# Gated attention, soft mixture and product layer on one core: carried products as four quadrant tiles, and another order on VectorE and TensorE

**Profiler page.** The page is one execution under the profiler, slowest core; times in us unless marked ns, Lnnn a source line. Parts: engine busy times, 40 slices in busy tenths (PEclk is TensorE's granted clock), DMA queues, the critical chain, the costliest instruction groups (busy, mean ns, idle before and its releaser), DMA issues.

```text
span 265.2 us, 7937 instructions
## 1 busy us (share of the span) xinstructions
PE 242.5 (91%) x3256; PEld 201.2 (76%) x3256; DVE 182.6 (69%) x459; ACT 111.9 (42%) x201; POOL 68.1 (26%) x98
## 2 busy tenths in 40 slices
PE   0357999899999999998999989999999999999995
PEld 0336998789989899887589345765677779999995
DVE  7982888688887988798277223647998856554450
ACT  4554265567584837543160023634600024344431
POOL 8322134344243517196203213310000000000000
PEclk9999999999999999999999999999999999999999
DMA  4957889886998868205999999940000002222222
GB/s 114 344 187 237 297 284 338 294 291 206 322 311 296 298 206 270 76 2 154 416 425 418 423 413 463 381 181 0 2 0 0 0 2 74 99 77 99 77 100 75
DMA packets 16675, 54.72 MB, mean 206 GB/s; under 512 B 3232, under 2 KB 6720, under 8 KB 15488
## 3 DMA queue, kind: packets, MB, share of 16 engines
q1 hardware_dynamic: 15440, 52.26, 54.4%
q10 hardware_dynamic: 1200, 1.97, 2.2%
HBM read 49.99 MB, written 4.23 MB: 204 GB/s over the span
## 4 chain that ended last, share of the span: by engine, by line
PE 80%; DVE 14%; issue 2%; ACT 2%; DMA 1%; POOL 0%; SPq 0%; DVEq 0%; POOLq 0%
PE ps L1012 68%; PE ps L1228 4%; PE ps L1102 3%; DVE attn L779 2%; PE ps L1108 2%; DVE attn L762 2%; DVE attn L791 1%; PE ps L1234 1%; DMA xTreg<-ig 1%; ACT freg L638 1%; DVE attn L792 1%; DVE xTreg L735 1%; DVE xTreg L733 1%; DVE xTreg L722 1%; DVE xTreg L727 1%
## 5 line engine op out<-in xcount | busy, mean ns | idle before, releaser
L1012 PE MATMUL ps<-attn 128*64 128x41 f32 (+3 forms) x2016 | 88.7, 248 | 3.2 <-POOL attn L519 1.5
L1012 PEld LDWEIGHTS ps<-attn 128*64 128x64 f32 (+1 forms) x2016 | 80.6, 136 | 10.9 <-DVE attn L762 4.3
L519 POOL TENSOR_TENSOR attn<-attn 128x160 f32<-128x160 f32 x48 | 24.8, 537 | 59.9 <-issue 46.2
L779 DVE SCALAR_TENSOR_TENSOR attn<-attn,small,ps 128x41 f32<-128x41 f32 x176 | 31.3, 249 | 2.2 <-PE ps L1012 2.1
L621 ACT ACTIVATE attn<-ps 128x512 f32<-128x512 f32 x24 | 14.3, 597 | 39.2 <-PE ps L1012 39.1
L1012 PE MATMUL ps<-Whr,Phr 128*128 128x320 f32 x96 | 30.0, 313 | 0.0
L1012 PE MATMUL ps<-Whr,Plr 128*128 128x320 f32 x96 | 29.7, 309 | 0.0
L1012 PE MATMUL ps<-Wlr,Phr 128*128 128x320 f32 x96 | 29.7, 309 | 0.0
L1012 PE MATMUL ps<-woreg,tlow 128*128 128x320 f32 x96 | 26.3, 433 | 0.0
L1012 PEld LDWEIGHTS ps<-woreg,tlow 128*128 128x128 f32 x96 | 18.1, 190 | 7.8 <-issue 0.5
L981 DVE TENSOR_TENSOR Plr<-tail,Phr 128x512 fp32r<-128x512 f32 x20 | 13.8, 690 | 13.0 <-ACT Phr L687 13.0
(11 more groups left out here) (166 smaller groups left out, 358.1 us busy)
## 6 DMA issues: line engine op xcount, KB each, us to landing
attn<-kk SPq DMA_DIRECT2D x24, 580.0 KB, 5.0
front<-w SPq DMA_DIRECT2D x10, 512.0 KB, 6.1
tail<-w SPq DMA_DIRECT2D x10, 512.0 KB, 8.5
xTreg<-w SPq DMA_DIRECT2D x4, 1280.0 KB, 13.8
xreg<-og SPq DMA_DIRECT2D x4, 960.0 KB, 8.2
xreg<-w SPq DMA_DIRECT2D x3, 1280.0 KB, 11.9
front<-wab SPq DMA_DIRECT2D x1, 3840.0 KB, 15.6
out<-tlow SPq DMA_DIRECT2D x24, 160.0 KB, 1.8
```

Source lines behind the costliest of these rows:

```text
L519: last = g.tensor_tensor(ksb[n % 2][:, c, 0:HU * D].rearrange("r (h e) -> r h e", h=HU), knb[n % NK][:, c], last_col[:, c].unsqueeze(2).to ...
L779: last = v.scalar_tensor_tensor(out=C[:, cc + 1, p], in0=C[:, cc, p], scalar=dcy[:, 2 * u + p, cc:cc + 1], in1=pUv[:, p, c, 0:VW], op0=ALU ...
L1012: return t_.matmul(o_, l_, r_, start=start, stop=stop)
```

**Old kernel.**

- median of three runs: 267.43 us (266.8 to 272.53)
- profiled execution, its own time: 267.02 us
- profiled execution, its span: 265.2 us
- PE busy in the span: 242.5 us (91%)
- DVE, ACT, POOL busy: 182.6, 111.9, 68.1 us
- 60 to 80 us: PE, PEld, DVE, ACT, POOL busy: 19.95, 18.37, 17.12, 13.82, 8.25 us
- 60 to 80 us: granted clock, DMA share: 1.00, 0.87
- idle of PEld ahead of L1012, ended by L762, whole window 20 to 125 us: 4.3 us in 14 waits
- one denominator on DVE (L797 to L799), 75.26 to 76.16 us: 0.20, 0.33, 0.30 us

**Task.**

```python
# q, k, v, o_gate: (4, 8, 768, 40); i_gate, f_gate: (4, 8, 768)
for t in range(S):
    m_new = np.maximum(f_gate[:, :, t] + m, i_gate[:, :, t])
    f_stab = np.exp(f_gate[:, :, t] + m - m_new)
    i_stab = np.exp(i_gate[:, :, t] - m_new)
    m = m_new
    C = f_stab * C + i_stab * outer(vt, kt)          # (B, H, 40, 40)
    n = f_stab * n + i_stab * kt
    h_tilde = C @ qt
    denom = np.maximum(np.abs(n @ qt), 1.0)
    y[:, :, t] = sigmoid(o_gate[:, :, t]) * h_tilde / denom
...
x = y as (3072, 320)
# a soft mixture with 32 slots and 8 experts (320 -> 1024 -> 320), then
out = ((x @ w_a) * (x @ w_b)) @ w_out                # 320 -> 1536 -> 320
```

**Modification.**

- The heads are put in another order in the inputs, so that the carried product of a head uses 40 rows of one half of the partitions in place of all 128 (with zeros). Four such products stand on the four quadrants of the array, and their results lie in two PSUM banks. The exponents get one bank in place of two.
- VectorE makes the weights of block n+1 ahead of the gather of block n. TensorE's order becomes inner(n), scores(n+1), carried(n), turn, updates(n+1), exponents(n+2).
- A key row is 4608 bytes long in place of 4640: the ones of the value columns are no longer loaded but set once by GpSimd, and ScalarE's copies leave them alone.
- The output gates are loaded in halves, and their tanh and its scaling stand in different blocks. The product of gate and output moves from VectorE (L805) to GpSimd for the units 0 to 5.
- Queries are loaded one block later on ScalarE's queue (behind the block's other work), and the first weights of the experts are loaded a little earlier.

```diff
@@ TensorE
             def exponents(n):
-                if n >= 2:
-                    pe.wait_ge(e_sb, n - 1)
+                if n >= 1:
+                    pe.wait_ge(e_sb, n)
...
             def carried(n):
                     for p in range(2):
-                        for hp in range(2):
-                            last = mm(pXv[64 * hp:64 * hp + 64, p, c, 0:VW], qb[n % NQ][:, hp, p, c * L:(c + 1) * L], Cb[u % 2][:, blk * CB + c, p])
+                        for r in range(2):
+                            hp, rows = r ^ p, slice(64 * r, 64 * r + D)
+                            last = mm(pXv[64 * hp:64 * hp + 64, p, c, 0:VW], qb[n % NQ][rows, r, p, c * L:(c + 1) * L], Cb[u % 2][rows, blk * CB + c, p])
...
             for n in range(NB):
                 inner(n)
-                carried(n)
                 if n + 1 < NB:
                     scores(n + 1)
+                carried(n)
+                if n >= 5 and n % 2:
+                    turn(n - 5)
+                    turn(n - 4)
+                if n + 1 < NB:
                     updates(n + 1)
                 if n + 2 < NB:
                     exponents(n + 2)
-                if n >= 5 and n % 2:
-                    turn(n - 5)
-                    turn(n - 4)
@@ VectorE
             for n in range(NB - 1):
+                weights(n + 1)
                 gather(n)
-                weights(n + 1)
                 state(n + 1)
                 if n >= NB - NBLK:
                     den_last(n)
                 elif n % NBLK == NBLK - 1:
                     denominator(n // NBLK)
-                elif n % NBLK == 0 and 1 <= n // NBLK < NU - 1:
-                    x_out(n // NBLK - 1)
@@ GpSimd
+            def product(u):
+
+                pool.wait_ge(gate_done, u + 1)
+                x = xtok[:, u // 2, :, 80 * (u % 2):80 * (u % 2) + 80].rearrange("r c (p d) -> r p c d", p=2)
+                for p in range(2):
+                    last = g.tensor_tensor(x[:, p], x[:, p], Tb[u % 2][:, p, :, 0:D], ALU.mult)
+                last.then_inc(x_sb, 1)
...
                 if n >= 4 and n % NBLK == 1:
                     gate(n // NBLK - 1)
...
+                if n >= 5 and n % NBLK == 2:
+                    product(n // NBLK - 1)
@@ ScalarE
-                s.activation(Eb[n % 2], psE[n % 2][:], ACT.Exp).then_inc(e_sb, 1)
-                if 2 <= n < NB - 2:
-                    load_upper(n + 2)
+                s.activation(Eb[n % 2], psE[:], ACT.Exp).then_inc(e_sb, 1)
                 spread(n)
                 if n >= 4 and n % NBLK == 1 and n // NBLK + 1 < NU:
+                    half_tanh(n // NBLK + 1)
+                if n >= 4 and n % NBLK == 2 and n // NBLK + 1 < NU:
                     sigmoid(n // NBLK + 1)
                 if n >= 7 and n % 2:
                     xT_evac(n - 7)
                     xT_evac(n - 6)
+                if 1 <= n < NB - 3:
+                    load_upper(n + 3)
@@ PSUM
+        psX = ctx.enter_context(nc.psum_tensor("ps45", [128, 1024], F32))
+        pXv = psX[:, :].rearrange("r (p n) -> r p n", p=2)[:, :, 0:CB * VN].rearrange("r p (c e) -> r p c e", c=CB)
```

More of the change, by code:

```diff
@@ L176, in take @@
             return a - n
[L177 to L183, removed]
+        QW = 2 * CB * L
+        qb = [view(take(2 * QW), 2 * QW).rearrange("r (h p t) -> r h p t", h=2, p=2) for _ in range(NQ)]
+        KT, VD = 2 * HU * D, 2 * HU * D
+        kkb = [view(take(QW + KT + VD), QW + KT + VD) for _ in range(NK)]
+        kb = [x[:, 0:QW].rearrange("r (p t) -> r p t", p=2) for x in kkb]
+        kvb = [x[:, QW:QW + KT + VD] for x in kkb]
+        vdb = [x[:, KT:KT + VD].rearrange("r (m e) -> r m e", e=D) for x in kvb]
+        knb = [x[:, 0:KT].rearrange("r (c h e) -> r c h e", c=2, h=HU) for x in kvb]
         VB = 2 * HU * VW + 8
@@ L251, in build @@
         Wh, Wl = (w[:, :].rearrange("r (k n) -> r k n", k=4) for w in (Whr, Wlr))
-        ps = [ctx.enter_context(nc.psum_tensor(f"ps{i}", [128, 512], F32)) for i in range(8)]
-        psE, psS, psY, psX, psU, psT = ps[0:2], ps[2], ps[4], ps[5], ps[6], [ps[7], ps[3]]
-        pXv, pYv, pUv = (t[:, 0:2 * CB * VN].rearrange("r (p c e) -> r p c e", p=2, c=CB) for t in (psX, psY, psU))
+        psE, psU, psS, psR = (ctx.enter_context(nc.psum_tensor(f"ps{i}", [128, 512], F32)) for i in range(4))
+        psX = ctx.enter_context(nc.psum_tensor("ps45", [128, 1024], F32))
+        psY, psQ = (ctx.enter_context(nc.psum_tensor(f"ps{i}", [128, 512], F32)) for i in (6, 7))
+        psT = [psQ, psR]
+        ps = [psE, psU, psS, psR, psX[:, 0:512], psX[:, 512:1024], psY, psQ]
+        pYv, pUv = (t[:, 0:2 * CB * VN].rearrange("r (p c e) -> r p c e", p=2, c=CB) for t in (psY, psU))
+        pXv = psX[:, :].rearrange("r (p n) -> r p n", p=2)[:, :, 0:CB * VN].rearrange("r p (c e) -> r p c e", c=CB)
         scr_b = nc.dram_tensor("scratch_b", [HEADS, 3, S], BF16).ap()
@@ L422, in load_exponents, with load_og, load_w1 @@
                     sp.dma_start(RE[r][rows], src[:, :, :, par, :]).then_inc(ld_exp[r], 16)
-            sp.wait_ge(zeroed, 4)
+            def load_og(b, part):
+                cols = slice(NC // 2 * part, NC // 2 * part + NC // 2)
+                sp.dma_start(xtok[:, b, cols], og[b, :, cols]).then_inc(ld_og[b], 16)
+            def load_w1(j):
+                cols = slice(j % 5 * F, j % 5 * F + F)
+                sp.dma_start(w1s[j // 5][:, cols], w1[j // 5, :, cols]).then_inc(ld_w1p[j // 5], 16)
+            sp.wait_ge(ld_const, 16)
             for n in range(3):
@@ L427, in _ @@
                 load_lower(n)
-            sp.dma_start(xtok[:, 0], og[0]).then_inc(ld_og[0], 16)
+            for part in range(2):
+                load_og(0, part)
             sp.wait_ge(parts_b, 1)
@@ L437, in _ @@
             load_exponents(1)
-            sp.dma_start(xtok[:, 1], og[1]).then_inc(ld_og[1], 16)
+            for j in range(2):
+                load_w1(j)
+            for part in range(2):
+                load_og(1, part)
             sp.dma_start(phis, phi).then_inc(ld_phi, 16)
@@ L444, in _ @@
                     load_keys(n + 1)
-                if n % NBLK == 2 and n // NBLK + 1 < NU:
+                if n % NBLK == 1 and n // NBLK + 1 < NU:
                     load_exponents(n // NBLK + 1)
[L447 to L452, removed]
+                if n in (5, 7, 11, 13):
+                    load_og(2 + (n - 5) // 6, (n - 5) % 6 // 2)
+                elif n % 2 == 0 and 6 <= n < 22:
+                    load_w1(n // 2 - 1)
             sp.wait_ge(y_ps, NB)
@@ L486, in _ @@
             for r in range(NQ):
-                if r < NV:
-                    g.memset(vb[r][:].rearrange("r a n -> r (a n)"), 0.0)
-                g.memset(qb[r][:].rearrange("r h p t -> r (h p t)"), 0.0).then_inc(zeroed, 1)
+                g.memset(qb[r][:].rearrange("r h p t -> r (h p t)"), 0.0).then_inc(q_zero, 1)
+            for r in range(NV):
+                g.memset(vb[r][:].rearrange("r a n -> r (a n)"), 0.0).then_inc(zeroed, 1)
+            for r in range(NV):
+                pool.wait_ge(zeroed, NV)
+                for par in range(2):
+                    half = vb[r][64 * par:64 * par + 64, par, 0:2 * HU * VW].rearrange("r (m e) -> r m e", e=VW)
+                    g.memset(half[:, :, D:VW], 1.0).then_inc(ones_set, 1)
+            pool.wait_ge(ones_set, 2 * NV)
             for r in range(2):
@@ L584, in spread, with gates, half_tanh @@
                 else:
-                    act.wait_ge(zeroed, n + 1)
+                    act.wait_ge(ones_set, 2 * (n + 1))
                 for par in range(2):
                     rows = slice(64 * par, 64 * par + 64)
-                    s.copy(vb[n % NV][rows, par, 0:VD], vdb[n % NK][rows]).then_inc(v_sb, 1)
+                    s.copy(vb[n % NV][rows, par, 0:2 * HU * VW].rearrange("r (m e) -> r m e", e=VW)[:, :, 0:D], vdb[n % NK][rows]).then_inc(v_sb, 1)
+            act.wait_ge(ld_const, 16)
             load_upper(0)
-            act.wait_ge(ld_const, 16)
             exponent_rows(s.copy, 0).then_inc(rows_done, 1)
+            def gates(u):
+                return xtok[:, u // 2, :, 80 * (u % 2):80 * (u % 2) + 80]
+            def half_tanh(u):
+                act.wait_ge(ld_og[u // 2], 32)
+                x = gates(u)
+                s.activation(x, x, ACT.Tanh, scale=0.5).then_inc(tanh_done, 1)
             def sigmoid(u):
-                act.wait_ge(ld_og[u // 2], 16)
-                x = xtok[:, u // 2, :, 80 * (u % 2):80 * (u % 2) + 80]
-                s.activation(x, x, ACT.Tanh, scale=0.5).then_inc(tanh_done, 1)
                 act.wait_ge(tanh_done, u + 1)
+                x = gates(u)
                 s.activation(x, x, ACT.Copy, scale=0.5, bias=0.5).then_inc(sig_done, 1)
@@ L747, in _ @@
             v_.wait_ge(eG_t, 1)
-            src = psT[0][:, 0:NC * HEADS].rearrange("r (c u h) -> r c u h", c=NC, h=2)
+            src = psT[0][:, 0:NC * HEADS].rearrange("r (c u a p) -> r c u a p", c=NC, a=2, p=2)
```

(24 more changed lines are left out.)

58 lines of the change are left out of this document (30 added, 28 removed).

**Outcome.** New time over old: 1.0068, so slower.

The changed kernel takes 269.13 us (median of four runs, 268.53 to 269.66); the kernel before, run beside it, had a median of 269.52 us over four runs, 266.8, 267.43, 271.61 and 272.53. The upper two of these lie over 1.5% above its fastest run, count as a slow state and are left out of the ratio. Against the other two the ratio is 1.0068, with a 95% interval of 1.0047 to 1.0089: slower by about 1.8 us, where 263 us was forecast. Later, beside 19 other runs of the kernel before (median 267.88 us), the changed kernel came out at 269.02 us and a ratio of 1.0041 (1.0001 to 1.0081), which is 1.1 us and just clear of level. Its profiled execution took 269.14 us, with a span of 267.3 us.

What follows compares the result with a forecast made beforehand. TensorE was taken to bound the attention stage at about 4.05 us a block; a mean block of about 3.85 us saves 0.2 us, times 24 is 4.8 us, nothing added for loads: 263 us, range 257 to 269.

Steps and rivals of the forecast that it cites:

- 0.2 us a block: Attention stage: the mean block gets 0.2 us shorter, times 24 blocks, 4.8 us in all.
- Carried products: TensorE, each attention block: if four quadrants really run side by side, the carried stretch falls from 0.9 to about 0.45 us.
- Blocks without a turn: Attention blocks with no transposes of finished output: they stay at 3.55 us, though TensorE's work could be 3.05 us.
- the ring: TensorE and VectorE: gather(n-1), inner(n), scores(n+1), weights(n+1), gather(n) wait on each other, 3.55 us with 0.25 us drain.
- blocks with one: Attention blocks with a turn, every second one, 1.0 us for the turn: they come to 4.05 us.
- the mean of 3.85 us over 24 blocks: Attention stage: a mean block is about 3.85 us, 0.2 us less than before.
- On GpSimd the product lies off the path: Attention: the product of gate and output, moved from VectorE to GpSimd, holds nothing up; losing it helps VectorE.
- The way to slower that was named: Quadrant products bound by their 32 loads gain nothing, longer ring adds 0.3 us a block: about 274 us; slower 0.09.

**Why the prediction was wrong.**

The prediction said 263 us: quadrants shorten each block's carried products, a longer ring between TensorE and VectorE takes a part of that back, and 0.2 us a block over 24 blocks remains, 4.8 us. The kernel came out at 269.13 us, 0.68% slower than before (0.47 to 0.89%), and in a later series 0.41% (0.01 to 0.81%).

**The main cause.** What the quadrants gave was spent inside the attention by the moves made beside them, the new order above all, and the product on GpSimd, which comes late in that order. With the disturbances of the instruction fetches (told below) removed from both kernels, by moving ten loads behind the attention, the attention takes 99.62 us in the changed kernel and 99.66 us in the old one, from the first update to the logits, in one profile of each. The balance of the change's own work is zero: the new order takes 7.85 us for two regular blocks where the old order with the same quadrants takes 7.69, and in the new order the product on GpSimd comes late. With the old orders of TensorE and VectorE put back alone the kernel takes 265.40 us, 0.9894 of before (0.9813 to 0.9975); with the product put back on VectorE alone, 268.41 us, 0.9999 (0.9958 to 1.0041); with both put back, 265.08 us, 0.9866 (0.9821 to 0.9911). So the order carries most of it, and the product costs something in the new order only. With both put back and full rows as well the kernel takes 267.10 us, 0.9979 (0.9945 to 1.0012): the gain of 265.08 is the quadrants'.

**Carried products: direction right, size off.** The forecast was 0.90 us falling to 0.45 us a block. The stretch measured 0.61 us, and with full rows put back 0.90 again. Besides, the stretch ahead of it grew by 0.10 us (inner from 0.71 to 0.81 in the old order, scores from 0.90 to 1.00 in the new one), so the old order nets 0.23 us in blocks without a turn and 0.18 in those with one. The Trainium skill, "TensorEngine Tiling (Array Packing)", Key Properties, states that a change of the tiling mode drains the engine. By that rule each carried stretch would cost something at its edge; the 0.10 us agree with it, though no run here separates a drain from other costs of the switch.

**Blocks without a turn: the ring was seen and nearly sized; blocks with one: gain and number too high.** The forecast put a block without a turn at 3.55 us, held there by the ring of gather, inner, scores and weights. It takes 3.65 us in the changed kernel, and 3.59 before: a loss of 0.06. TensorE stands before the inner products in each of them (13 waits for the gather in the first profile, 4.2 us) since the weights now go ahead of the gather on VectorE. The 0.10 us that the ring's sum lacks are as much as the scores, one of its terms, grew (0.90 to 1.00 us). All of the forecast gain had thus to come from blocks with a turn, 4.05 us in place of 4.5. They take 4.20 for 4.51, since the carried products gave less, and there are ten in 24 blocks, since none comes in the first five; the mean of 3.85 us over 24 blocks counted every second one. (The mean of the forecast's own 3.55 and 4.05 is 3.80; its 3.85 lies above this, it may be for the blocks with a denominator on VectorE, and by 3.80 the forecast would have been 1.2 us lower still.) In the 22 distances from the scores of block 1 to those of block 23, undisturbed, 9 x 0.31 = 2.8 us are gained and 13 x 0.06 = 0.8 us lost; one irregular block of the old kernel (4.21 us for 3.60) adds 0.6. This regular part is a gain of 2.6 us, about half of the 4.8 us that were forecast.

**"On GpSimd the product lies off the path": false.** A turn needs the product. Of a unit u that is 1, 3 or 5, TensorE turns the first block in its block 3u+4, but the product stands in GpSimd's block 3u+5, behind the scaled keys; at 84 us the transposes stood idle 1.15 us for it. Undisturbed, such a turn block takes 5.10 us for 4.20, three times 0.90 us, and the block ahead of it 3.88 for 3.65, where TensorE waits longer for the gather, which VectorE does behind a denominator. In the old kernel the blocks of this kind cost 0.25 us more each, three times. That is 3 x 1.13 less 3 x 0.25, 2.6 us, and cancels the regular part: 88.79 us against 88.76 between the same two marks. With four transposes in each block in place of eight in every second, and ScalarE's copies of them moved along, these waits are gone, those for the gather fall from 4.2 us to 1.6, and the changed kernel takes 264.87 us, 0.9874 of before (0.9818 to 0.9929), against 269.02 us on the same chip.

**What lies between level and 0.4 to 0.7% slower.** The forecast added nothing for fetches of instructions. TensorE stops inside runs of products in both kernels, always a whole number of some 124.5 matmul records apart and until some 1.4 to 1.6 us after a 16 KB instruction packet has ended. With 5.2 MB of data loads moved out of the attention there was no stop in three profiles, one of the old kernel and two of the changed one. Beside them the rise of TensorE's clock at the start falls at 22 to 24 us in most profiles and at 28 to 31 us in five of 17 (in one of these read from its matmuls of 421 ns, since its record of the clock is missing), in either kernel. In the changed kernel a rise at 28.7 us cost 1.24 us (366 ns a matmul for 247 up to there). In two profiles a stop was followed by 4 us with a granted clock of 0.57 or 0.66 on the mean, a mixture of the two levels, 1.2 and 2.4 GHz. The Trainium skill, "TensorE: Matmul & The Clock Gate", Part 1, calls the number of slow matmuls at a start variable from run to run; the profiles agree. Against the undisturbed 99.6 us, these things cost 1.1, 4.1 and 3.7 us in three profiles of the old kernel (one stop each; 2.6 of the 3.7 us are a late rise of the clock) and 3.1 and 3.9 us in two of the changed one (two and three stops). So it is shown that disturbances of this kind cost 1 to 4 us in an execution and that the attention of the two kernels is level without them. That the changed kernel draws more of them, by the 1.1 to 1.8 us that it was measured slower, would account for the ratio and fits the counts of stops. But the means of these five costs are 3.0 and 3.5 us, only 0.5 apart, and five profiles prove neither: this part stays open. The first profile of the old kernel, on which the forecast rested, happened to be a lightly disturbed one.

**The way to slower that was named did not happen.** It had quadrants bound by their loads and gaining nothing, and a longer wait on the ring, at 274 us. They gained; the changed kernel with its carried products over all 128 rows takes 273.33 us, near that figure.

**What to carry to other kernels.**

When a loop has two kinds of blocks, cost a change for each kind and count them; a mean hides that one kind is bound by a ring and the other by work. Work moved to an idle engine is off the path only if its consumer's place in the order leaves time for it: here GpSimd's product cost 0.3 us in the old order (265.40 us for 265.08, inside the noise) and was waited for 0.9 us three times in the new one. Spreading the consumer, the turns, over all blocks was worth 4.2 us, the relief of the wait for the gather included. And a stop in the middle of a run of products, with no wait in the program, is to be set beside the trace's instruction packets before any semaphore is blamed.

**What the runs showed of the hardware that was not expected.**

- Fetches of instructions stand in the same DMA engines as data, and one that comes late stops TensorE for 0.6 to 2.5 us from record to record; with the loads of the expert weights inside the attention it happened in 12 of 14 profiles, with them outside (share of the data queue 53.8% for 67.7%) in none of three. The two others without a stop had carried products over all 128 rows.
- Behind stops of 2.45 and 1.15 us the granted clock fell, to 0.57 and 0.66 on the mean of 4 us; behind stops of 1.58, 1.64 and 1.97 us it did not, so that the stop as the cause is not shown.
- Four 64x64 tiles with 41 columns ran a stretch of 32 records in 0.61 us where two tiles side by side took 0.90, and the stretch ahead of it became 0.10 us longer.
- A turn of eight transposes takes 1.00 us, one of four 0.56, in both orders.
